# The second block's first product of a two-block float32 kernel as seven block products per pair of slices instead of eight

**Trace summary.** How to read it: one execution, slowest core, us unless ns; L and a number is a source line. 1 busy time by engine, 2 the same in 40 slices (tenths; PEclk the granted TensorE clock), 3 DMA queues, 4 the chain that set the end, 5 groups by cost and what they waited for, 6 DMA issues and landing times.

```text
span 1016.7 us, 11653 instructions
## 1 busy us (share of the span) xinstructions
PE 999.1 (98%) x4610; PEld 832.2 (82%) x4610; DVE 632.0 (62%) x640; ACT 655.6 (64%) x733; POOL 89.2 (9%) x95
## 2 busy tenths in 40 slices
PE   7979999999999999999999999999999999999997
PEld 6868888888888888878888888888888888888886
DVE  3357887887887887899645445445545545544443
ACT  2247887887787787778766566565555655565554
POOL 3370000000000005860000000000000000000000
PEclk9979999999999999999999999999999999999999
DMA  9420010010010010230020020010002002000101
GB/s 241 132 83 1 1 42 1 1 41 1 1 42 1 1 42 32 63 135 0 1 78 1 1 83 1 1 51 33 0 1 83 1 1 78 1 1 0 42 1 42
DMA packets 8482, 34.59 MB, mean 34 GB/s; under 512 B 1338, under 2 KB 2042, under 8 KB 6508
## 3 DMA queue, kind: packets, MB, share of 16 engines
q1 hardware_dynamic: 5612, 25.03, 7.4%
q0 software_dynamic: 2816, 8.82, 2.9%
HBM read 21.34 MB, written 12.48 MB: 33 GB/s over the span
## 4 chain that ended last, share of the span: by engine, by line
PE 59%; DVE 1%; ACT 0%; issue 0%; DVEq 0%; ACTq 0%
PE ACC L397 11%; PE ACC L402 10%; PE ACC L398 10%; PE PQ L382 8%; PE PQ L381 8%; PE PQ L380 8%; DVE Gl L625 1%; PE PQ L353 0%; PE PQ L354 0%; PE PQ L359 0%; PE PQ L355 0%; PE PQ L358 0%; PE PQ L360 0%; PE PQ L357 0%; DVE H L607 0%; DVE Gl L627 0%
## 5 line engine op out<-in xcount | busy, mean ns | idle before, releaser
L397 PE MATMUL ACC<-Gh,W 128*128 128x512 f32 (+1 forms) x768 | 298.7, 389 | 3.8 <-DVE Gl L625 2.8
L398 PE MATMUL ACC<-Gl,W 128*128 128x512 f32 (+1 forms) x768 | 297.0, 387 | 0.0
L627 DVE TENSOR_TENSOR Gl<-G,Gh 128x1024 fp32r<-128x1024 f32 (+1 forms) x96 | 115.5, 1203 | 214.6 <-ACT Gh L483 214.6
L402 PE MATMUL ACC<-Gh,W 128*128 128x512 f32 (+1 forms) x768 | 234.7, 387 | 0.0
L542 ACT ACTIVATE H<-PQ 128x1024 f32<-128x1024 f32 (+1 forms) x96 | 97.1, 1011 | 131.0 <-PE PQ L382 131.0
L397 PEld LDWEIGHTS ACC<-Gh,W 128*128 128x128 f32 x768 | 144.7, 188 | 38.1 <-issue 4.4
L398 PEld LDWEIGHTS ACC<-Gl,W 128*128 128x128 f32 x768 | 144.8, 188 | 28.0
L402 PEld LDWEIGHTS ACC<-Gh,W 128*128 128x128 f32 x768 | 144.0, 188 | 25.4
L483 ACT ACTIVATE Gh<-G 128x1024 fp32r<-128x1024 f32 (+1 forms) x96 | 100.1, 1042 | 75.2 <-PE ACC L402 71.5
L382 PE MATMUL PQ<-y_hl,W3l 128*128 128x512 f32 (+1 forms) x384 | 147.9, 385 | 0.0
L381 PE MATMUL PQ<-y_hl,W3h 128*128 128x512 f32 (+1 forms) x384 | 147.9, 385 | 0.0
(11 more groups left out here) (70 smaller groups left out, 922.5 us busy)
## 6 DMA issues: line engine op xcount, KB each, us to landing
xr<-in_x SPq DMA_DIRECT2D x16, 384.0 KB, 4.2
raw<-in_w POOLq DMA_DIRECT2D x24, 256.0 KB, 3.1
y_scratch<-y_st SPq DMA_DIRECT2D x5, 1024.0 KB, 3.9
y_in<-y_scratch SPq DMA_DIRECT2D x5, 1024.0 KB, 8.2
out_y<-y_st SPq DMA_DIRECT2D x5, 1024.0 KB, 5.8
wn<-in_wa POOLq DMA_DIRECT2D x4, 256.0 KB, 11.0
wn<-in_wb POOLq DMA_DIRECT2D x4, 256.0 KB, 11.7
out_y<-y_st SPq DMA_DIRECT2D x2, 512.0 KB, 3.3
```

The source lines that it names most:

```text
L397: mm(o, W[:, 0, sl], Gh[:, j, c:c + w], start=f == 0, stop=False)
L398: mm(o, W[:, 0, sl], Gl[:, j, c:c + w], start=False, stop=False)
L402: ins = mm(o, W[:, 1, sl], Gh[:, j, c:c + w], start=False, stop=f == NF - 1)
L627: tt(Gl[:, j, 0:n], G[:, j, 0:n], f32(Gh[:, j, 0:n]), ALU.subtract).then_inc(lo_ready, 1)
```

**Timings so far.**

- median of 3 runs: 1018.0 us (1017.17 to 1018.95)
- profiled execution, its own time: 1018.47 us
- its span in the profile: 1016.7 us
- TensorE busy (matmul): 999.1 us, 98%
- VectorE busy: 632.0 us, 62%
- ScalarE busy: 655.6 us, 64%
- GpSimd busy: 89.2 us, 9%
- mean granted TensorE clock: 0.994 of full speed

**Task.**

```python
X = np.fft.fft(np.fft.fft(x, axis=1), axis=2)      # x: 2 x 3008 x 256
t = X.real.reshape(6016, 256)

h = t @ w_in                                       # first block, 256 x 2048
g = np.where(h > 0.0, h, np.exp(np.minimum(h, 0.0)) - 1.0)
y = g @ w_out                                      # 2048 x 256

h = y @ w2_in                                      # second block, 256 x 2048
g = np.maximum(h, 0.0) + alpha * np.minimum(h, 0.0)
out = g @ w2_out                                   # 2048 x 256
```

**Modification.** Two neighbouring slices are worked as a pair. The first product of the pair is a product of 2 x 2 blocks (two slices by two parts of the 256 rows, times two parts by two token halves), which takes eight block products of three matmuls. It is now made of seven, by the scheme of Strassen and Winograd: seven combinations of the weight blocks, seven of the activation blocks (`YS`), seven products, and sums of them. Some of the sums are made inside PSUM, where a bank is copied ("seed") and added to; others by copies of a bank to SBUF (`u2`, `u3`) and additions on VectorE. A bank is thus added to, read, added to again, and read again. The weights' combinations and parts are made by GpSimd during the first block, stored in DRAM, and loaded at the turn to the second. The activations' combinations are made by VectorE, split by ScalarE and VectorE (for the first tile all by GpSimd). The activation with the slope is now two operations on VectorE, `min(h, 0) * alpha` and then `max(h, 0) +` that, and ScalarE copies instead of applying Relu. The second product is broken into four groups of three matmuls, set between the seven products; per pair there are 8 groups as before. ACC is read out one bank at a time.

```diff
+NP = NF // 2
...
+NQ7 = 7
+Y0_ORDER = (0, 4, 5, 3, 1, 6, 2)
+YS_ORDER = (0, 4, 1, 5, 6, 3, 2)
+W3_FROM = 4
+W4_A = 3
+W4_CUTS = (3, 6, 10, 13, 16)
...
+    w3_dram = nc.dram_tensor("w3_scratch", [PT, NP, NQ7, 2, PT], fp32).ap()
+    w4_dram = nc.dram_tensor("w4_scratch", [PT, NF, 2, D], fp32).ap()
...
+    W2 = at("W2", 4 * KB, [PT, NF, 2, D], f32r)
+    u2 = at("u2", 0, [PT, TW], fp32)
+    u3 = at("u3", 2 * KB, [PT, TW], fp32)
...
+            for n in range(len(W4_CUTS) - 1):
+                a, b = W4_CUTS[n], W4_CUTS[n + 1]
+                sp.wait_ge(w4_stored, 64)
+                sp.wait_ge(down_done, NF * LAST + b - W4_A)
+                sp.dma_start(f32(W2[:, a - W4_A:b - W4_A, :, :]), w4_dram[:, a:b, :, :]).then_inc(w4_loaded[n], 16)
...
+            def pace():
+                gp.wait_ge(up_done, W3_FROM + steps[0] * 3 // 4)
+                steps[0] += 1
...
+            for u in range(NP // 2):
+                for j in range(2):
+                    gp.dma_start(raw[:, j, :], w3_in[:, j * F + u * 512:j * F + (u + 1) * 512]).then_inc(raw_in[j], 16)
...
+                pace()
+                chain(gp.tensor_tensor(f32(lo[4]), a21, a22, ALU.add))
+                pace()
+                chain(gp.tensor_tensor(f32(lo[5]), f32(lo[4]), a11, ALU.subtract))
+                pace()
+                chain(gp.tensor_tensor(f32(lo[6]), a11, a21, ALU.subtract))
+                pace()
+                chain(gp.tensor_tensor(f32(lo[2]), a12, f32(lo[5]), ALU.subtract))
+                for q, src in ((0, a11), (1, a12), (3, a22), (2, f32(lo[2])), (4, f32(lo[4])), (5, f32(lo[5])), (6, f32(lo[6]))):
+                    pace()
+                    chain(hi_of(hi[q], src))
+                    pace()
+                    chain(gp.tensor_tensor(lo[q], src, f32(hi[q]), ALU.subtract))
+                gp.dma_start(w3_dram[:, 2 * u:2 * u + 2, :, :, :], f32(stage[:, :, :, :, :])).then_inc(w3_stored, 16)
...
+            for v in range(4):
...
+                    pace()
+                    chain(hi_of(stage4[:, 2 * j:2 * j + 2, 0, :], src))
+                    pace()
+                    chain(gp.tensor_tensor(stage4[:, 2 * j:2 * j + 2, 1, :], src, f32(stage4[:, 2 * j:2 * j + 2, 0, :]), ALU.subtract))
+                gp.dma_start(w4_dram[:, 4 * v:4 * v + 4, :, :], f32(stage4[:, :, :, :])).then_inc(w4_stored, 16)
...
+            gp.wait_ge(f2_done, NT)
+            for n in range(3):
+                gp.dma_start(f32(W3a[:, 2 * n:2 * n + 2, :, :, :]), w3_dram[:, 2 * n:2 * n + 2, :, :, :]).then_inc(w3_loaded[n], 16)
+            gp.wait_ge(w4_stored, 64)
+            gp.dma_start(f32(W4a[:, :, :, :]), w4_dram[:, 0:W4_A, :, :]).then_inc(w4a_loaded, 16)
+            gp.dma_start(f32(W3b[:, :, :, :, :]), w3_dram[:, NP - 2:NP, :, :, :]).then_inc(w3_loaded[3], 16)
...
+            def sum0(q, a, b):
+                gp.wait_ge(up_done, NF * LAST + 2 * Y0_ORDER.index(q) + 2)
+                chain(gp.tensor_tensor(YT[0][q][:, :], a, b, ALU.subtract))
+            def parts0(q, src):
+                gp.wait_ge(up_done, NF * LAST + 2 * Y0_ORDER.index(q) + 2)
+                chain(hi_of(ys0(q, 0), src))
+                gp.tensor_tensor(ys0(q, 1), src, f32(ys0(q, 0)), ALU.subtract).then_inc(y0_ready, 1)
...
+            parts0(0, y_block(1, 1))
+            sum0(4, y_block(1, 2), y_block(1, 1))
+            sum0(5, y_block(2, 2), YT[0][4][:, :])
+            parts0(4, YT[0][4][:, :])
...
-            def up2(t, f, m):
-                s = NF * t + f
-                j = f % 2
...
-                for sign, w in ((0, TW), (1, m)):
-                    o = PQ[:, j, sign * TW:sign * TW + w]
-                    for c in range(ND):
-                        sl = slice(c * F + f * PT, c * F + (f + 1) * PT)
-                        mm(o, W3h[:, sl], mov(0, sign * ND + c, w), start=c == 0, stop=False)
-                        mm(o, W3h[:, sl], mov(1, sign * ND + c, w), start=False, stop=False)
-                        ins = mm(o, W3l[:, sl], mov(0, sign * ND + c, w), start=False, stop=c == ND - 1)
-                ins.then_inc(up_done, 1)
...
+            def product(n, q, bank, w, start):
+                t, p = n // NP, n % NP
+                if p == 0:
+                    if t:
+                        pe.wait_ge(ysl_ready, NQ7 * (t - 1) + YS_ORDER.index(q) + 1)
+                    else:
+                        pe.wait_ge(y0_ready, Y0_ORDER.index(q) + 1)
+                hi, lo = YS[t % 2][q][:, 0, 0:w], YS[t % 2][q][:, 1, 0:w]
+                o = bank[:, 0:w]
+                mm(o, w3(p, q, 0), hi, start=start, stop=False, skip_group_check=True)
+                mm(o, w3(p, q, 0), lo, start=False, stop=False, skip_group_check=True)
+                mm(o, w3(p, q, 1), hi, start=False, stop=True, skip_group_check=True).then_inc(p_done[q], 1)
...
+            def down(s, g):
+                j, d, sign = s % 2, g // 2, g % 2
+                if g == 0:
+                    pe.wait_ge(lo_ready, s + 1)
...
+                    if first and sign == 0:
+                        pe.wait_ge(accp_ready, 2 * (n // NP) + d + 1)
+                    if first and sign == 1:
+                        pe.wait_ge(accm_ready, 2 * (n // NP) + d + 1)
+                c = sign * TW
+                o = ACC[:, sign * ND + d, 0:w]
+                sl = slice(d * PT, (d + 1) * PT)
+                mm(o, W[:, 0, sl], Gh[:, j, c:c + w], start=first, stop=False)
+                mm(o, W[:, 0, sl], Gl[:, j, c:c + w], start=False, stop=False)
+                ins = mm(o, W[:, 1, sl], Gh[:, j, c:c + w], start=False, stop=last)
+                if g == 3:
+                    ins.then_inc(down_done, 1)
+                elif last:
+                    ins.then_inc(acc_done, 1)
...
+            def pair(n):
+                a, b = S1 + 2 * n - 3, S1 + 2 * n - 2
+                t, p = n // NP, n % NP
+                m = minus(n)
+                if t == 0 and p % 2 == 0:
+                    pe.wait_ge(w3_loaded[p // 2], 16)
+                if n == 0:
+                    pe.wait_ge(comb_ready, S1 - 1)
+                else:
+                    pe.wait_ge(c11_ready, n)
+                product(n, 0, bank_a, TW, True)
+                if n < 2:
+                    pe.wait_ge(comb_ready, S1)
+                    pe.wait_ge(qs_ready, S1)
+                else:
+                    pe.wait_ge(c12_ready, n - 1)
+                product(n, 4, bank_e(n), m, True)
+                down(a, 0)
+                down(a, 1)
+                pe.wait_ge(seed_ready, n + 1)
+                product(n, 5, bank_b, TW, False)
+                product(n, 1, bank_a, TW, False)
+                down(a, 2)
+                pe.wait_ge(u2_ready, n + 1)
+                product(n, 6, bank_b, TW, False)
+                down(a, 3)
+                down(b, 0)
+                pe.wait_ge(u3_ready, n + 1)
+                product(n, 3, bank_b, TW, False)
+                down(b, 1)
+                down(b, 2)
+                pe.wait_ge(c22_ready, n + 1)
+                product(n, 2, bank_e(n), m, False)
+                down(b, 3)
...
-            def second(s):
-                j, n = s % 2, width(s)
-                act.wait_ge(up_done, s + 1)
-                act.wait_ge(g_ready, s - 1)
-                fn(H[:, j, 0:n], PQ[:, j, 0:n], ACT.Relu)
-                act.wait_ge(lo_ready, s - 1)
-                fn(G[:, j, 0:n], PQ[:, j, 0:n], ACT.Relu, scale=-1.0).then_inc(act_ready, 1)
...
+            def acc_plus(n, d):
+                act.wait_ge(acc_done, 3 * (n - NT + 1) + 2 * d + 1)
+                act.wait_ge(y_stored, y_free(n))
+                fn(y_st[:, 0, d, :], ACC[:, d, :], ACT.Copy).then_inc(accp_ready, 1)
...
+            def ys_hi(t, q, src):
+                act.wait_ge(yt_ready, 4 * (t - 1) + {4: 1, 5: 2, 6: 3, 3: 4}.get(q, 1))
+                fn(YS[t % 2][q][:, 0, :], src, ACT.Copy).then_inc(ysh_ready, 1)
...
+            for n in range(NT * NP):
+                t, p = n // NP, n % NP
+                act.wait_ge(p_done[0], n + 1)
+                if n:
+                    act.wait_ge(c21_ready, n)
+                fn(bank_b, bank_a, ACT.Copy).then_inc(seed_ready, 1)
+                if n:
+                    g_hi(S1 + 2 * n - 2, None)
+                if p == 1:
+                    acc_plus(NT + t - 1, 0)
+                act.wait_ge(p_done[5], n + 1)
+                if n:
+                    act.wait_ge(c12_ready, n)
+                fn(u2[:, :], bank_b, ACT.Copy).then_inc(u2_ready, 1)
+                act.wait_ge(p_done[1], n + 1)
+                act.wait_ge(g_ready, S1 + 2 * n)
+                fn(H[:, 1, 0:TW], bank_a, ACT.Copy).then_inc(c11_ready, 1)
+                act.wait_ge(p_done[6], n + 1)
+                if n:
+                    act.wait_ge(c22_ready, n)
+                fn(u3[:, :], bank_b, ACT.Copy).then_inc(u3_ready, 1)
+                if p == 1:
+                    acc_plus(NT + t - 1, 1)
```

(166 more changed lines are left out.)

195 lines of the change are left out of this document (89 added, 106 removed).

**Predicted.** The prediction took TensorE to bound the second block. From 1018 us it subtracted 30 us of removed matmuls and added 3.5 us of costs, giving 991.5 us, range 987 to 1004.

**After the run.** Change in run time: -2.7%.

The kernel after takes 989.93 us (median of 4 runs, 986.72 to 992.6) against 1017.59 us before (median of 4 runs, 1015.24 to 1018.95). The ratio is 0.9729, 95% interval 0.9698 to 0.9759: 27.7 us or 2.7% faster.

The account below looks back on a forecast made before the run.

Parts of the forecast that it names:

- The mechanism: Second block: TensorE, busy 200 of 200 us and never waiting, sheds three of 24 first-product matmuls per pair, 0.226 us each.
- the costs: Additions to the time: 1 us first block, 1 us turn and tile changes, 1 to 2 us end; 3.5 us in the sum.
- The removed work: TensorE matmuls saved in the second block: 27.2 us in 40 full pairs, 2.7 us in the last tile, together 29.9 us.
- The term for the first block: GpSimd's new work, spread over the first block, was allowed to cost 1 us.
- VectorE was said to fit: Second block: VectorE's work per pair, every pass at full price, takes 9.9 us, just below TensorE's 10.2 us.
- The slower case: Second block: full-price slope pass makes VectorE's string late by 0.7 us or more per pair, 1025 us; slower given 0.05.
- The copies between products: Second block: copies between products have 1.3 to 2 us of other matmuls to hide behind, so no lasting wait.

**Why the prediction was right.**

It said 991.5 us and 989.9 was measured. The mechanism was right; of the costs, the sum fits better than its parts. The main cause is the number of matmuls on an engine that never pauses: three of 24 first-product matmuls are gone from each of 48 pairs, and TensorE, busy for 200 of 200 us in the second block before and after, issues one of 512 columns every 0.226 us. A pair fell from 10.88 to 10.20 us, just the three. With three matmuls put back into each pair the kernel took 1020.8 us against 1015.0 for the kernel before on the same chip, and the pair was at 10.88 again; with three more left out it took 957.6 us and a pair 9.52. The price followed the count both ways.

Point by point:

- The removed work was put at 29.9 us: 27.2 in the full tiles, 2.7 in the last. Full tiles gave exactly 27.2, the last 3.3 (0.41 us a pair, not 0.34: six matmuls of 384 columns go and three of 512 come, and those of 384 stand 0.17 to 0.18 us apart where the columns alone would give 0.17).
- The costs were put at 3.5 us in all: 1 in the first block, 1 at the turn and the tile changes, 1 to 2 at the end. By the traces: five tile changes at 0.20 us, a wait of 0.8 for the first seed, and 1.7 us more at the end (a wait of 2.1 us for a low part against 0.4), 3.5 in the second block alone. The term for the first block had the wrong sign. It was read from a stretch up to 440 us, where TensorE lost 0.6 us in the kernel before; six waits for VectorE's low part between 440 and 463 us, beside GpSimd's old work, lay outside it. With that work moved earlier the block got 1.1 us shorter where 1 us more was allowed, so that the total of 3.5 fits is luck; it is 2.4.
- VectorE was said to fit, at 9.9 us of 10.2 a pair with every pass at full price. It fits better: the one-source slope pass takes 745 ns in place of 1260, and VectorE is busy for 166 of 200 us, 8.4 us a pair. The Trainium skill ("VectorE: DVE Perf Modes", the perf-mode tier table) has such a pass in fp32 at twice the rate of a two-source one; the trace agrees in kind, at 1218 against 745 ns, a factor of 1.6 for 1024 columns.
- The slower case was a string of addition, join, join and low part that reaches TensorE late by 0.7 us a pair if the slope pass runs at full price, 1025 us. Tried, with the pass at 1218 ns, it is late by 0.20 us a full pair, by nothing in the last tile, and the kernel takes 997.3 us. The string had 0.75 us to spare. The chain was named rightly, its lateness was put at over three times what it is.
- The copies between products were said to have other matmuls to hide behind. With the second product's groups moved out from between the products in 42 of 48 pairs the kernel took 1124.2 us. The order is thus worth more than four times the saving: without it seven products would lose to eight.

Not shown apart: what the preparation by GpSimd costs at its present pace, since no run leaves it out. Without the pacing the kernel took 3.1 us more. The 1.1 us are read from traces and were not tried by a run that moves GpSimd's work alone.

**What to carry to other kernels.**

Where one engine is busy without a pause at full clock, price a change by the operations it takes off that engine, and then ask of each new handoff only whether it ends before that engine comes to it; a total that fits (here VectorE at 83%) says less than the slack of the string, which was 0.75 us. A fast algebraic scheme adds dependent steps, and it pays only if independent work stands between them on the bound engine. Read what an engine off the path costs over the whole of its work and not from one stretch: here waits of a third of a microsecond, each too short for the list of waits, made up 1.1 us. Once the middle runs without a wait, what is left lies at the borders: placing each operation as soon as its inputs were there, and not where the formula has it, gave 2.2 us, and with the join in one pass 984.6 us against 988.2.

**What the hardware showed.**

- Short pauses of TensorE can cost more than themselves. With the seven products of a pair together and waits of 0.7 to 0.9 us before them, the granted clock fell to 0.51 for stretches such as 703.3 to 706.7 us, the level of 1.2 GHz, with 0.43 us for 512 columns in place of 0.226. At the end of the kernel after, behind the wait of 2.1 us, nine matmuls ran at that level in one profiled execution (1.6 us more) and none in another of the same kernel, so a wait of this length does not always do it; what decides is not shown. Busy times of the first by stretch (PE, PEld, DVE, ACT, POOL, clock, DMA share, GB/s); the granted clock is 0.51 and then 1.00:

```profile
976.00:979.40 3.40, 3.40 (x9) 2.89 (x10) 0.88 (x1) 0.00 (x0) 0.00 (x0) 0.51 0.00 0
979.60:982.50 2.90, 2.90 (x15) 2.35 (x13) 0.56 (x1) 1.05 (x2) 0.00 (x0) 1.00 0.00 0
```

- GpSimd and VectorE slow each other when both read two tensors in SBUF. In the kernel after VectorE's join of 896 columns takes 1.08 us alone and 2.19 beside GpSimd subtractions, which themselves go from 1.30 to 2.15 us; VectorE's additions out of PSUM stay at 0.69. The Trainium skill ("GPSIMD Engine Reference", Specifications) has GpSimd share its SBUF interfaces with VectorE, with contention when VectorE has two SBUF inputs; these rows agree. The first fence is from VectorE's timeline, the second from GpSimd's:

```profile
439.12 1.08 DVE L819 SCALAR_TENSOR_TENSOR G<-H,G 128x896 f32<-128x896 f32 x1
...
442.18 1.92 DVE L842 SCALAR_TENSOR_TENSOR Gl<-G,Gh 128x896 fp32r<-128x896 f32 x1 [0.24 <-ACT Gh L670]
444.02 2.19 DVE L819 SCALAR_TENSOR_TENSOR G<-H,G 128x896 f32<-128x896 f32 x1
446.34 0.69 DVE L813 TENSOR_TENSOR H<-PQ,Qs 128x512 f32<-128x512 f32 x1
```

```profile
443.10 2.15 POOL L392 TENSOR_TENSOR YT<-y_in 128x512 f32<-128x512 f32 x1
...
451.04 1.29 POOL L392 TENSOR_TENSOR YT<-y_in,YT 128x512 f32<-128x512 f32 x1
```
